# The first tile of a kernel's last stage in halves of 512 columns, and its first three tiles in another order

### Which function is being tuned?

```python
h = x @ w_in                              # x = c @ slot_out, 4608 x 512; h is 4608 x 1024
e = np.exp(h - np.max(h, -1))
solu = h * e / (np.sum(e, -1) + 1e-9)
ln = (solu - mean(solu)) / np.sqrt(var(solu) + 1e-6) * g_ln
return ln @ w_out                         # 4608 x 512
```

### What does the change do?

For tile 0 the maximum is taken per half and joined by a small minimum (the stored value is the negated maximum); exponential, product, turn and high part run as two instructions of 512 columns each, with a semaphore after the first, and TensorE starts on the first four chunks of `project_hi` when their high part is there. Sums of the two halves are added by two small GpSimd instructions. TensorE's, ScalarE's and VectorE's lists for tiles 0 to 2 are reordered, and 14 filling matmuls become 6.

```diff
             def row_scale(m, x):
+                if isinstance(m, int) and tile(m, x) == 0:
+                    pool.wait_ge(u_half, 1)
+                    small(1, nc.gpsimd.tensor_tensor(u_sum, u_sum, half_st[:, 3:4], ALU.add))
+                    small(2, nc.gpsimd.tensor_tensor(e_sum, e_sum, half_st[:, 2:3], ALU.add))
...
             def turn_tile(x):
-                pe.wait_ge(u_ready, x + 1)
+                if x == 0:
+                    pe.wait_ge(u_half, 1)
+                else:
+                    pe.wait_ge(u_ready, x + 1)
                 for fc in range(FC):
+                    if x == 0 and fc == FC // 2:
+                        last.then_inc(ut_half, 1)
+                        pe.wait_ge(u_ready, 1)
                     last = nc.tensor.transpose(ps[:, 2 * x + fc // 4, (fc % 4) * P:(fc % 4 + 1) * P],
                                                u_sb[x % 3][:, fc * P:(fc + 1) * P], ident[:, :])
...
             pe.wait_ge(g_ready, 2)
             for x in range(AHEAD):
                 hidden(0, x)
-            keep_warm(10)
+            keep_warm(6)
             turn_tile(0)
-            keep_warm(4)
-            project_hi(0, 0, range(FC // 2))
+            project_hi(0, 0)
             turn_tile(1)
             hidden(0, AHEAD)
-            project_hi(0, 0, range(FC // 2, FC))
+            project_lo(0, 0)
+            project_hi(0, 1)
             turn_tile(2)
-            project_lo(0, 0)
             hidden(0, AHEAD + 1)
-            project_hi(0, 1)
-            hidden(0, AHEAD + 2)
             project_lo(0, 1)
             project_hi(0, 2)
+            hidden(0, AHEAD + 2)
             project_lo(0, 2)
...
+            def first_exp(f):
+                act.wait_ge(hmax_ready, 1)
+                nc.scalar.activation(e_sb[0][:, f * 512:(f + 1) * 512], ps[:, f, :], ACT.Exp, bias=st[:, 0, 0:1],
+                                     accum_out=half_st[:, 2:3] if f == 0 else st[:, 0, 1:2])\
+                  .then_inc((e_half, e_ready)[f], 1)
+
+            def first_high(f):
+                act.wait_ge((ut_half, ut_psum)[f], 1)
+                nc.scalar.activation(u_hi[0][:, 4 * f:4 * f + 4, :].rearrange("p q s -> p (q s)"), ps[:, f, :], ACT.Copy)\
+                  .then_inc((hi_half, hi_ready)[f], 1)
+
...
-            exp_h(0, 0)
+            first_exp(0)
+            first_exp(1)
+            first_high(0)
+            first_high(1)
             exp_h(0, 1)
-            high(0, 0)
-            exp_h(0, 2)
             square(0, 0)
             high(0, 1)
+            exp_h(0, 2)
+            exp_h(0, 3)
             square(0, 1)
-            exp_h(0, 3)
             scaled_out(0, 0, False)
             high(0, 2)
             square(0, 2)
...
-            max_h(0, 0)
+            def first_max():
+                for f in range(2):
+                    dve.wait_ge((hh_half, hh_psum)[f], 1)
+                    link(nc.vector.tensor_reduce(half_st[:, f:f + 1], ps[:, f, :], AX.X, ALU.max, negate=True))
+                nc.vector.tensor_tensor(st[:, 0, 0:1], half_st[:, 0:1], half_st[:, 1:2], ALU.min).then_inc(hmax_ready, 1)
+
+            def first_times(f):
+                dve.wait_ge((e_half, e_ready)[f], 1)
+                c = slice(f * 512, (f + 1) * 512)
+                nc.vector.scalar_tensor_tensor(u_sb[0][:, c], ps[:, f, :], 1.0, e_sb[0][:, c], ALU.mult, ALU.mult,
+                                               accum_out=half_st[:, 3:4] if f == 0 else st[:, 0, 2:3])\
+                  .then_inc((u_half, u_ready)[f], 1)
+
+            first_max()
+            first_times(0)
+            first_times(1)
             max_h(0, 1)
-            times_exp(0, 0)
+            dve.wait_ge(hi_half, 1)
+            low(0, 0)
+            times_exp(0, 1)
             max_h(0, 2)
-            times_exp(0, 1)
-            low(0, 0)
-            times_exp(0, 2)
             max_h(0, 3)
             low(0, 1)
+            times_exp(0, 2)
             times_exp(0, 3)
             turn_blocks(0, 3)
             low(0, 2)
```

More of the change, by code:

```diff
@@ L100, in build @@
         consts = sb("consts", [P, 8])
+        half_st = sb("half_st", [P, 4])
         CONSTS = (-0.5, 1.0 / FF, -1.0 / FF, TINY, LN_EPS)
@@ L186, in build @@
                              "wo_hi_done", "ghi_done", "g_ready"))
+        hh_half, e_half, u_half, ut_half, hi_half = (sem(n) for n in (
+            "hh_half", "e_half", "u_half", "ut_half", "hi_half"))
         c_cur_ready, hh_psum, hmax_ready, e_ready, u_ready, nmean_ready, sq_ready, blk_ready, hi_ready, lo_ready, \
@@ L646, in hidden @@
                     last = nc.tensor.matmul(ps[:, 2 * (x % 3) + f, :], c_cur[x % 2][:, :], g, start=True, stop=True)
+                    if f == 0 and isinstance(m, int) and tile(m, x) == 0:
+                        last.then_inc(hh_half, 1)
                 last.then_inc(hh_psum, 1)
             def turn_tile(x):
-                pe.wait_ge(u_ready, x + 1)
+                if x == 0:
+                    pe.wait_ge(u_half, 1)
+                else:
+                    pe.wait_ge(u_ready, x + 1)
                 for fc in range(FC):
+                    if x == 0 and fc == FC // 2:
+                        last.then_inc(ut_half, 1)
+                        pe.wait_ge(u_ready, 1)
                     last = nc.tensor.transpose(ps[:, 2 * x + fc // 4, (fc % 4) * P:(fc % 4 + 1) * P],
@@ L660, in project_hi @@
                         pe.wait_ge(y_ready, tile(m, x - 1))
-                    pe.wait_ge(hi_ready, tile(m, x + 1))
+                    if isinstance(m, int) and tile(m, x) == 0:
+                        pe.wait_ge(hi_half, 1)
+                    else:
+                        pe.wait_ge(hi_ready, tile(m, x + 1))
                 for fc in chunks:
+                    if fc == FC // 2 and isinstance(m, int) and tile(m, x) == 0:
+                        pe.wait_ge(hi_ready, 1)
                     nc.tensor.matmul(ps[:, bank, :], u_hi[buf][:, fc, :], wo_hi[:, fc, :], start=fc == 0, stop=False)
@@ L947, in row_scale @@
                 e_sum, u_sum, sq, n_mean, e2, var, scale = (st[:, x % CYCLE, n:n + 1] for n in range(1, 8))
-                n = 5 * tile(m, x)
+                n = 5 * tile(m, x) + 2
                 pool.wait_ge(u_ready, tile(m, x + 1))
+                if isinstance(m, int) and tile(m, x) == 0:
+                    pool.wait_ge(u_half, 1)
+                    small(1, nc.gpsimd.tensor_tensor(u_sum, u_sum, half_st[:, 3:4], ALU.add))
+                    small(2, nc.gpsimd.tensor_tensor(e_sum, e_sum, half_st[:, 2:3], ALU.add))
                 nc.gpsimd.tensor_tensor(n_mean, u_sum, minus_recip, ALU.mult).then_inc(nmean_ready, 1)
```

### Where does the old version spend its time?

One profiled execution on the slowest core, in us unless ns is written; L12 is line 12 of the kernel. 1 busy time (PEld: TensorE's weight loads), 2 busy tenths in 40 slices (PEclk: granted clock), 3 DMA queues, 4 the chain that ended last, 5 costly groups with the idle time before them and its releaser, 6 DMA issues.

```text
span 412.5 us, 9784 instructions
## 1 busy us (share of the span) xinstructions
PE 378.3 (92%) x3638; PEld 279.3 (68%) x3638; DVE 275.9 (67%) x389; ACT 217.4 (53%) x362; POOL 110.7 (27%) x333
## 2 busy tenths in 40 slices
PE   6877798987988998978999999999999999999996
PEld 5645455554555336655887888888888888888885
DVE  2266298694788553207759788878888888788840
ACT  1528265582442014005768767676767676767641
POOL 0041414505340200001345332333233323332210
PEclk9989699998999999999999999999999999999999
DMA  7999999999999799930147765776666666666651
GB/s 287 399 341 404 374 410 357 367 401 343 411 407 361 269 398 412 407 155 2 56 160 245 249 224 181 243 253 222 210 226 232 227 205 227 231 222 211 218 190 51
DMA packets 48579, 111.20 MB, mean 270 GB/s; under 512 B 4128, under 2 KB 21664, under 8 KB 47392
## 3 DMA queue, kind: packets, MB, share of 16 engines
q1 hardware_dynamic: 48544, 110.71, 73.2%
HBM read 83.96 MB, written 26.74 MB: 268 GB/s over the span
## 4 chain that ended last, share of the span: by engine, by line
PE 73%; DVE 7%; DMA 6%; issue 5%; ACT 5%; POOL 2%; SPq 1%; ACTq 0%; POOLq 0%
PE ps L675 15%; PE ps L663 15%; PE ps L664 15%; DMA region<-q 4%; PE ps L590 4%; PE ps L565 4%; PE ps L646 3%; PE ps L274 3%; PE ps L608 2%; DMA region<-k 2%; PE ps L322 1%; PE ps L258 1%; POOL region L874 1%; PE ps L329 1%; ACT region L989 1%
## 5 line engine op out<-in xcount | busy, mean ns | idle before, releaser
L663 PE MATMUL ps<-wo_hi,u_hi 128*128 128x512 f32 x288 | 112.2, 389 | 0.2 <-ACT u_hi L1144 0.2
L664 PE MATMUL ps<-wo_lo,u_hi 128*128 128x512 f32 x288 | 112.0, 389 | 0.0
L675 PE MATMUL ps<-wo_hi,u_lo 128*128 128x512 f32 x288 | 71.4, 390 | 0.9 <-DVE u_lo L1509 0.9
L675 PEld LDWEIGHTS ps<-wo_hi,u_lo 128*128 128x128 f32 x288 | 53.9, 188 | 12.5 <-DVE u_lo L1509 1.4
L663 PEld LDWEIGHTS ps<-wo_hi,u_hi 128*128 128x128 f32 x288 | 54.1, 188 | 11.9 <-ACT u_hi L1144 0.6
L664 PEld LDWEIGHTS ps<-wo_lo,u_hi 128*128 128x128 f32 x288 | 54.0, 188 | 11.2
L1480 DVE TENSOR_REDUCE st<-ps 128x1 f32<-128x1024 f32 x36 | 43.9, 1222 | 25.5 <-PE ps L646 25.5
L1157 ACT ACTIVATE wslots<-ps,st 128x1024 f32<-128x1024 f32 x36 | 40.2, 1118 | 30.8 <-DVE st L1480 30.8
L1162 ACT ACTIVATE wslots<-wslots,st 128x1024 f32<-128x1024 f32 x36 | 41.5, 1154 | 22.5 <-POOL st L950 22.4
L1490 DVE SCALAR_TENSOR_TENSOR wslots<-ps,wslots 128x1024 f32<-128x1024 f32 x36 | 44.1, 1224 | 9.2 <-ACT wslots L1157 4.8
L1509 DVE TENSOR_TENSOR u_lo<-wslots,u_hi 128x1024 fp32r<-128x1024 f32 x33 | 40.1, 1215 | 6.1 <-ACT u_hi L1150 6.1
(11 more groups left out here) (154 smaller groups left out, 534.6 us busy)
## 6 DMA issues: line engine op xcount, KB each, us to landing
u_dram<-wslots SPq DMA_DIRECT2D x33, 512.0 KB, 2.7
wslots<-u_dram SPq DMA_DIRECT2D x132, 128.0 KB, 2.7
region<-w SPq DMA_DIRECT2D x8, 2048.0 KB, 17.3
wslots<-w SPq DMA_DIRECT2D x6, 2048.0 KB, 10.7
region<-k SPq DMA_DIRECT2D x8, 1152.0 KB, 7.6
region<-q SPq DMA_DIRECT2D x8, 1152.0 KB, 8.5
out<-wslots SPq DMA_DIRECT2D x36, 256.0 KB, 2.3
region<-v SPq DMA_DIRECT2D x4, 1280.0 KB, 8.5
```

What stands on the lines that cost most here:

```text
L663: nc.tensor.matmul(ps[:, bank, :], u_hi[buf][:, fc, :], wo_hi[:, fc, :], start=fc == 0, stop=False)
L664: nc.tensor.matmul(ps[:, bank, :], u_hi[buf][:, fc, :], wo_lo[:, fc, :], start=False, stop=False)
L675: last = nc.tensor.matmul(ps[:, bank, :], u_lo[buf][:, fc, :], wo_hi[:, fc, :], start=False, stop=fc == FC - 1)
```

### How long did it take before?

| | |
|---|---|
| three runs, us | 413.26, 415.12, 415.85; median 415.12 |
| profiled execution | 414.25 us, span 412.5 us, mean granted TensorE clock 0.983 |
| TensorE busy over the span | 92% |
| share of TensorE in the chain that ended last | 73% |
| last stage, one turn of a tile on TensorE (8 transposes), in the chain | 0.87 us |
| `hidden` of one tile, in the chain | 0.47 us |
| one matmul of `project_hi` in a row of them, in the chain | 0.23 us |
| `project_lo` of one tile (8 matmuls), in the chain | 1.81 us |
| ScalarE `exp_h`, 1024 columns, and reading its sum | 1.12 us and 0.19 us |
| VectorE `max_h`, 1024 columns | 1.22 us |

### What did the forecast say?

TensorE bounds the stage from tile 4 on, so tile 3's low projection sets the end. The first projection gains 1.9 us, but tile 2's later turn delays the chain: 1.1 us slower, 416.2 us, range 414.2 to 418.2.

### What happened to the run time?

Run time stayed within half a per cent, up by 0.44%.

The changed kernel took 416.98 us (median of 20 runs), the kernel before 415.41 us (median of 20 runs made beside them). The ratio is 1.0044, with a 95% interval of 1.0026 to 1.0062: 1.8 us slower, between 1.1 and 2.6. The two medians themselves lie 1.6 us apart; the ratio is an estimate of its own, without the few slow executions. The profiled execution took 415.41 us, with a span of 413.6 us.

A forecast was written before the change was run, and what follows sets the result against it.

The forecast's parts named there:

- the start of tile 3's low projection: Last stage: TensorE is full from tile 4 on, so the end moves by as much as this start, 219.88 us before.
- the chain from tile 2's high part to that start: From 203.70 us on it holds no TensorE work, running over ScalarE, GpSimd and VectorE with hardly a pause.
- a first projection 1.9 us earlier: Start of the last stage: halves of tile 0 let TensorE start projecting near 193.15 us instead of 195.09.
- half an exponential: Tile 0 on ScalarE: a half instruction was put at about 0.60 us.
- the maximum in halves: Tile 0: two passes and a minimum, claimed to gain nothing.
- 11.5 us of TensorE work: From the first projection at 193.15 us to tile 2's turned values; its high part starts at 204.7 us, not 203.70.
- The forecast of 1.1 us: Whole kernel: slower by this much, as tile 2's squares, row scale and everything behind move 1.0 to 1.1 us later.
- a fall of TensorE's clock: In the shorter filling, 6 matmuls for 14: would cost a few us more; no chance of its own given.

### Why was the prediction right?

**Main cause.** The new order on TensorE puts tile 2's turn behind all 16 high matmuls of tile 1 (and the low projection of tile 0). Tile 2's high part on ScalarE starts 16.74 us after the stage's first hidden matmul instead of 15.38 us, and everything behind it moves with it: 1.36 us later, of the 1.8 us (1.1 to 2.6) by which the kernel is slower. The order by itself costs 3.03 us there, and the halves give 1.67 back. Moving that one turn forward past six matmuls, with all else as changed, brought the place back to 15.40 us, and that kernel took 413.85 us, 0.9967 (0.9933 to 1.0001) of the kernel before. All these places come from one trace for each kernel.

**What sets the end.** The prediction took the start of tile 3's low projection as what decides the end, since TensorE is full behind it. From that start to the end of the span it was 192.54 to 192.63 us in six kernels. It also took the chain from tile 2's high part to that start to be free of TensorE's speed: squares of tile 2, row scale on GpSimd, squares of tile 3, exponential and product of tile 4, and so on. That chain lasted 16.17 or 16.18 us in all six.

**What the halves bring.** Predicted was a first projection 1.9 us earlier, at 193.15 us. It came at 193.24, but in part by luck, for the stage started 0.18 us earlier in this trace. Counted from the first hidden matmul, the sum had it at 4.83 us and the trace at 5.10 us, where before it was 6.77: a gain of 1.67 us. Of the 0.27 us that are missing, 0.16 are the maximum and the rest small terms, such as half an exponential at 0.69 us where the sum took 0.60. With whole tiles the exponential starts 190.35 - 188.32 = 2.03 us after the first hidden matmul, with halves 190.33 - 188.14 = 2.19 us: the maximum in halves, taken to gain nothing, costs a little, as two passes of 0.70 us and a minimum of 0.16 replace one pass of 1.22. With the halves and the old order the low projection of tile 3 started 1.44 us earlier than before, so the halves as a whole cost nothing.

The Trainium skill, "Perfetto Trace Analysis", section "Optimizing Scalar/DVE Operations", says that breaking up instructions may let work be completed sooner where ScalarE or VectorE leave gaps on other engines, and that a VectorE instruction on PSUM carries about 125 ns of its own. This case's traces agree with the first at the place itself: the first projection starts 1.67 us sooner. On the second they show the same order of size: two half maxima of 0.70 us take 0.18 us more than one whole of 1.22, which lies between the 125 ns and about twice that, the section's figure for profiled times.

**What the order costs.** Predicted were 11.5 us of TensorE work from the first projection to tile 2's high part; it took 204.88 - 193.24 = 11.64 us. In the kernel before, the same stretch took 203.70 - 195.09 = 8.61 us. The difference is 3.03 us. It is not simply the two projections that now stand ahead of the turn (1.82 and 3.63 us), for in the kernel before the high part did not start when the turn was done:

```profile
200.20 1.03 PE L652 MATMUL ps<-ident,wslots 128*128 128x128 f32 x8
...
203.11 0.69 ACT L1170 ACTIVATE wslots<-ps,st 128x512 f32<-128x512 f32 x1 [1.75 <-PE ps L675]
203.70 1.02 ACT L1144 ACTIVATE u_hi<-ps 128x1024 fp32r<-128x1024 f32 x1
```

Tile 2 was turned at 201.23 us, but ScalarE's list has the copy of tile 0's result ahead of tile 2's high part, and that copy waited 1.75 us for tile 0's low projection. So the low projection stood in the path before as well. What the new order adds is tile 1's 3.63 us; what falls away is the copy's 0.6 us, which is now done while TensorE is busy. The prediction's difference was right, but it didn't say what held the high part before. With whole instructions and the new order the high part of tile 2 came 3.03 us later than before and the kernel took 418.31 us, 1.0069 (1.0030 to 1.0109) of before. So the change is -1.67 by the halves and +3.03 by the order: +1.36 us.

**The size.** The forecast of 1.1 us lies at the lower edge of the measured 1.1 to 2.6. The trace shows 1.36: the forecast's own sum gave 0.95 (204.65 against 203.70, rounded up), and it was short by the 0.27 us of the halves and by 0.14 us of the TensorE work. That the time moved by more, 1.8 us by the ratio and 1.6 us between the two medians, is not explained by the traces and may be scatter.

**The clock.** The prediction feared a fall of TensorE's clock at the start of the stage, where 6 filling matmuls replace 14; there the granted clock stayed at 1.00. It did fall later: behind TensorE's pause of 2.1 us matmuls followed each other every 0.43 us instead of 0.23 (1.2 instead of 2.4 GHz). With that pause filled by eight matmuls the clock stayed at 1.00 and tile 3's low projection still started 32.94 us after the first hidden matmul, against 32.92 without: TensorE only waited 1.5 us longer for VectorE. In the changed kernel the slowed projection ended just as the low part was ready (at 221.00 us, with the low projection starting at 221.06), so the chain of waits runs through TensorE there, although it is not the cause.

### What carries over to other kernels?

An engine that is full later on need not set the time at a stage's start: look for the chain that ends where it becomes full, and ask which of its instructions feeds that chain. In an in-order list, a short instruction that feeds a long chain on other engines belongs ahead of bulk work that nothing waits for; here 0.9 us of transposes behind another 3.6 us of projection cost 3.03 us, where splitting a whole tile had won 1.67. The same holds for ScalarE's list: in the kernel before, and with the halves alone, tile 2's high part stood behind a copy that waited for TensorE. With the copy behind it, it could have started up to 2.3 us earlier (an estimate: 203.70 us less 201.36, when ScalarE had become free). No run tried that, and whether the chain behind would follow is open. And when a chain of waits runs through slowed matmuls, see what else would have ended at the same time before blaming the clock.

### What was not expected of the hardware?

The clock's fall behind a pause did not come each time. In the changed kernel TensorE stood still from 213.10 to 215.14 us, and the granted clock of the stretch behind was 0.71. In the kernel with the order alone it stood still for as long, from 216.80 to 218.83 us, before the same work, and the granted clock stayed at 1.00. The Trainium skill, "TensorE: Matmul & The Clock Gate", section "What's actually happening", says of the slow matmuls at a kernel's start that the same kernel shows another number of them from run to run. These are falls behind a pause, in two kernels with one trace each, so no run here shows it.
